# List by rows built beside the first gathers, weights loaded behind them, and four of six last-stage evictions on ScalarE

### What does this kernel compute?

```python
# attention over (4, 8, 576, 64): scores below their row's maximum minus tau are masked out
scores = scale * np.matmul(q, k.transpose(0, 1, 3, 2))
thresh = np.max(scores, axis=-1, keepdims=True) - tau
attn = softmax(np.where(scores >= thresh, scores, -1e9))       # with 1e-9 added to the sum
x = np.matmul(attn, v).transpose(0, 2, 1, 3).reshape(2304, 512)
# experts: each token goes to one of 8
logits = x @ w_gate                                            # (2304, 8)
expert_idx = np.argmax(logits, axis=1)
gate_w = softmax(logits)[np.arange(2304), expert_idx]
for e in range(8):
    mask = expert_idx == e
    out[mask] = gate_w[mask, None] * (np.maximum(x[mask] @ w1[e], 0.0) @ w2[e])   # 512 -> 1024 -> 512
# last stage
return (out @ w_a) * (out @ w_b) @ w_out                       # 512 -> 1536 -> 512
```

### What does the change do?

In routing, the matmuls, the copy and the buffer of the list by rows go away, and the digits that they use are kept. In the block after it TensorE makes that list ahead of the first transposes, and VectorE copies it out behind the table of experts. SyncE stores it, waits for the first gathers, and then loads the second expert's lower weights. In the last stage ScalarE evicts four of a tile's six banks, all in the next tile's chunk 0, and VectorE the other two at the end of that chunk. The digits of the list and those of the gate share a buffer. The core of the diff:

```diff
@@ routing @@
                 dve.wait_ge(s_inv, 1)
                 nc.vector.tensor_copy(places[:, :], place_ps[:, :])
-                dve.wait_ge(s_inv, 2)
-                nc.vector.tensor_copy(place_rows[:, :], place_rows_ps[:, :])
...
-                for t in range(TB):
-                    for v in range(2):
-                        last = nc.tensor.matmul(place_rows_ps[:, :], digits[:, t, v, :], lanes[:, t, :],
-                                                start=(t == 0 and v == 0), stop=(t == TB - 1 and v == 1))
-                last.then_inc(s_inv, 1)
@@ feed_forward: sync @@
-                sp.dma_start(places_dram.rearrange("(h q) o -> h (q o)", q=P), kept["place_rows"][:, :]).then_inc(s_stored, 16)
+                sp.wait_ge(s_prow, 1)
+                sp.dma_start(places_dram.rearrange("(h q) o -> h (q o)", q=P), place_rows[:, :]).then_inc(s_stored, 16)
+                sp.wait_ge(s_rows, 16 * GROUPS)
                 sp.dma_start(w_raw[:, 0:8, :], io["w"][1, :, 0:8]).then_inc(s_raw1, 16)
                 sp.wait_ge(s_table, 1)
                 sp.wait_ge(s_stored, 16)
@@ feed_forward: tensor @@
                     elif f == 0:
-                        pe.wait_ge(s_os, MS * n)
+                        pe.wait_ge(s_os_act, SCALED_BY_ACT * n)
+                        pe.wait_ge(s_os_dve, (MS - SCALED_BY_ACT) * n)
...
+                for t in range(TB):
+                    for v in range(2):
+                        last = nc.tensor.matmul(bank[5][0:COLS, 0:P], kept["digits"][:, t, v, :], kept["lane_hot"][:, t, :],
+                                                start=(t == 0 and v == 0), stop=(t == TB - 1 and v == 1))
+                last.then_inc(s_inv, 1)
                 transposes(0, (0, 1, 2, 3))
@@ feed_forward: scalar @@
+                def scaled(n, first, end):
+
+                    at_least(act, s_ost, 16 * MS * n)
+                    if n == 0 and first == 0:
+                        act.wait_ge(s_gate, 9)
+                    for s in range(first, end):
+                        act.wait_ge(s_o, MS * n + s + 1)
+                        nc.scalar.activation(out_sb[:, s, :], o_ps[s][:, :], ACT.Copy,
+                                             scale=gate[:, n * MS + s:n * MS + s + 1]).then_inc(s_os_act, 1)
...
+                    n, f = q // FC, q % FC
+                    if f == 0 and n:
+                        scaled(n - 1, 0, 2)
                     act.wait_ge(s_g, q + 1)
                     if q > 1:
                         multiplied_out(act, q - 2)
                     nc.scalar.copy(gh[q % 2][:, :], g[:, :]).then_inc(s_gh, 1)
+                    if f == 0 and n:
+                        scaled(n - 1, 2, SCALED_BY_ACT)
...
+                scaled(MTILES - 1, 0, SCALED_BY_ACT)
@@ feed_forward: vector @@
-                    if f == 1 and n:
-                        for s in range(3, MS):
-                            scaled(n - 1, s)
                     if q + 1 < STEPS:
                         for k in range(3):
                             chunk_lo(q + 1, k)
...
                     if f == 0 and n:
-                        for s in range(3):
-                            scaled(n - 1, s)
+                        scaled(n - 1)
...
                 expert_table()
+                dve.wait_ge(s_inv, 1)
+                nc.vector.tensor_copy(place_rows[:, :], bank[5][0:COLS, 0:P]).then_inc(s_prow, 1)
                 x_lo(0, range(KD))
@@ feed_forward: gpsimd @@
                     pool.wait_ge(s_gpart, 5)
+                    pool.wait_ge(s_inv, 1)
...
-                        pool.wait_ge(s_os, n * MS + s + 1)
+                        if s < SCALED_BY_ACT:
+                            pool.wait_ge(s_os_act, SCALED_BY_ACT * n + s + 1)
+                        else:
+                            pool.wait_ge(s_os_dve, (MS - SCALED_BY_ACT) * n + s - SCALED_BY_ACT + 1)
```

More of the change, by code:

```diff
@@ L72 @@
 SUMS = 7
+SCALED_BY_ACT = 4
 OPERANDS = ((0, 0), (1, 1), (5, 5), (4, 3), (3, 4), (6, 2), (2, 6))
@@ L692, in routing @@
     s_raw1, s_raw2, s_whi, s_wlo1, s_wlo2 = splits
-    lanes, high, ex, count, firsts, place_rows = (kept[k] for k in ("lane_hot", "high_hot", "gate_exp", "expert_count",
-                                                                    "expert_first", "place_rows"))
+    lanes, high, ex, count, firsts, digits = (kept[k] for k in ("lane_hot", "high_hot", "gate_exp", "expert_count",
+                                                                "expert_first", "digits"))
     with ExitStack() as ctx:
@@ L706, in routing @@
         place_ps = psum("place_ps", [P, COLS])
-        place_rows_ps = psum("place_rows_ps", [COLS, P])
         buf("kept_for_later", [P, KEPT])
@@ L722, in routing @@
         lo = buf("pos_low", [P, TB], BF16)
-        digits = buf("token_digits", [P, TB, 2, COLS], BF16)
         s_ones = sem("ones_ready")
@@ L840, in _ @@
                 nc.gpsimd.memset(ones[:, :], 1.0).then_inc(s_ones, 1)
-                nc.gpsimd.memset(digits[:, :, :, :], 0.0).then_inc(s_clear, 1)
+                nc.gpsimd.memset(digits[:, :, 0:2, :], 0.0).then_inc(s_clear, 1)
                 pool.wait_ge(s_clear, 1)
@@ L844, in _ @@
                 nc.gpsimd.tensor_tensor(
-                    digits[:, :, :, 0:TB], high[:, :, :].unsqueeze(2).broadcast_to([P, TB, 2, TB]),
+                    digits[:, :, 0:2, 0:TB], high[:, :, :].unsqueeze(2).broadcast_to([P, TB, 2, TB]),
                     rules[:, R_DIGITS:R_DIGITS + 2 * TB].rearrange("q (t v) -> q t v", v=2).unsqueeze(3)
@@ L883, in feed_forward @@
         y = part("y", work_at, y_at, P, KD, NT)
+        place_rows = part("place_rows", work_at, GROUPS * DM, COLS, P, dt=I32)
         even_ps, odd_ps = bank[0][:, 0:HT], bank[1][:, 0:HT]
@@ L926, in feed_forward @@
         s_next = sem("next_places_loaded")
+        s_inv = sem("places_inverted_by_rows")
+        s_prow = sem("place_rows_ready")
         s_stored = sem("ordered_tokens_stored")
@@ L952, in feed_forward @@
         s_o = sem("out_ready")
-        s_os = sem("out_scaled")
+        s_os_act = sem("out_scaled_by_scalar")
+        s_os_dve = sem("out_scaled_by_vector")
         s_turn = sem("pool_turn2")
@@ L1167, in _ @@
                 for t in range(TB):
-                    last = nc.tensor.matmul(gate_ps, kept["lane_hot"][:, t, :], kept["gate_digits"][:, t, :, :],
+                    last = nc.tensor.matmul(gate_ps, kept["lane_hot"][:, t, :], kept["digits"][:, t, :, 0:TB],
                                             start=(t == 0), stop=(t == TB - 1))
@@ L1314, in window, with scaled @@
                             chunk_lo(0, k)
[L1316 to L1322, removed]
+                def scaled(n):
+                    at_least(dve, s_ost, 16 * MS * n)
+                    for s in range(SCALED_BY_ACT, MS):
+                        dve.wait_ge(s_o, MS * n + s + 1)
+                        nc.vector.tensor_scalar(out_sb[:, s, :], o_ps[s][:, :], gate[:, n * MS + s:n * MS + s + 1], None,
+                                                ALU.mult).then_inc(s_os_dve, 1)
                 def chunk(q):
@@ L1438, in _ @@
                     chunk(q)
-                for s in range(MS):
-                    scaled(MTILES - 1, s)
+                scaled(MTILES - 1)
             @block.gpsimd
@@ L1477, in gate_digits @@
                     pool.wait_ge(s_gpart, 5)
+                    pool.wait_ge(s_inv, 1)
                     nc.gpsimd.tensor_tensor(
-                        kept["gate_digits"][:, :, :, :], kept["high_hot"][:, :, :].unsqueeze(2).broadcast_to([P, TB, 3, TB]),
+                        kept["digits"][:, :, :, 0:TB], kept["high_hot"][:, :, :].unsqueeze(2).broadcast_to([P, TB, 3, TB]),
                         parts[:, :, 0:3].unsqueeze(3).broadcast_to([P, TB, 3, TB]), ALU.mult).then_inc(s_ghot, 1)
@@ L1614, in program @@
         for name, shape, dt in (("lane_hot", [P, TB, P], BF16), ("high_hot", [P, TB, TB], BF16),
-                                ("gate_parts", [P, TB, 4], BF16), ("gate_digits", [P, TB, 3, TB], BF16),
+                                ("gate_parts", [P, TB, 4], BF16), ("digits", [P, TB, 3, COLS], BF16),
                                 ("gate_exp", [P, TB, E], F32), ("gate_sum", [P, TB], F32), ("gate2", [P, TB], F32),
                                 ("gate_rest", [P, TB], F32), ("begins", [1, E, WMAX], F32), ("exists", [1, E, WMAX], F32),
-                                ("place_rows", [COLS, P], I32), ("below", [1, MTILES, E * WMAX], F32), ("needed", [1, E], F32),
+                                ("below", [1, MTILES, E * WMAX], F32), ("needed", [1, E], F32),
                                 ("expert_count", [1, E], F32), ("expert_first", [1, E], F32), ("windows", [1, 3, E], F32),
```

### What does the profiler show before the change?

The page is one execution under the profiler, slowest core; times in us unless marked ns, Lnnn a source line. Parts: engine busy times, 40 slices in busy tenths (PEclk is TensorE's granted clock), DMA queues, the critical chain, the costliest instruction groups (busy, mean ns, idle before and its releaser), DMA issues.

```text
span 1056.7 us, 19383 instructions
## 1 busy us (share of the span) xinstructions
PE 965.1 (91%) x6596; PEld 844.0 (80%) x6597; DVE 684.5 (65%) x1242; ACT 508.3 (48%) x888; POOL 514.3 (49%) x376
## 2 busy tenths in 40 slices
PE   4899999999973998999998999999989989999995
PEld 3676666666642998999988889988979989889994
DVE  6888888888843233332344665878767877766663
ACT  5877777777750244444544433433324433324330
POOL 4444444544332705554437745656465655554432
PEclk9999999999995998999998999999999999999998
DMA  4131322232512424445555133221141211221201
GB/s 169 57 114 56 133 78 93 96 130 82 190 47 107 130 106 137 172 162 202 206 203 190 60 117 120 66 85 60 60 180 60 88 61 62 92 89 60 90 1 60
DMA packets 39281, 112.79 MB, mean 107 GB/s; under 512 B 9711, under 2 KB 23812, under 8 KB 35260
## 3 DMA queue, kind: packets, MB, share of 16 engines
q1 hardware_dynamic: 26172, 77.48, 21.1%
q0 software_dynamic: 7872, 28.53, 7.7%
q10 hardware_dynamic: 5184, 6.10, 1.7%
HBM read 97.36 MB, written 14.72 MB: 106 GB/s over the span
## 4 chain that ended last, share of the span: by engine, by line
PE 53%; DVE 4%; POOL 4%; issue 3%; DMA 2%; ACT 1%; ACTq 1%; SPq 0%; POOLq 0%; DVEq 0%
PE bank L1022 13%; PE bank L1024 13%; PE bank L1023 13%; PE bank L1155 5%; PE bank L1156 5%; PE bank L1157 5%; POOL weights_lo L1448 2%; PE bank L1091 1%; DMA weights_raw<-in_w 1%; DMA rows<-token_rows,ordered_token 1%; DVE out_weights_lo L1296 1%; DVE chunk_lo L1296 1%; DVE out_sb L1321 1%; POOL tile_sums L1522 1%; DMA next_window_tokens<-ordered_tokens 1%
## 5 line engine op out<-in xcount | busy, mean ns | idle before, releaser
L1022 PE MATMUL bank<-tile_hi,chunk_hi 128*128 128x384 f32 x504 | 171.5, 340 | 13.1 <-DVE sum L1339 12.3
L1024 PE MATMUL bank<-tile_hi,chunk_lo 128*128 128x384 f32 x504 | 170.2, 338 | 0.0
L1023 PE MATMUL bank<-tile_lo,chunk_hi 128*128 128x384 f32 x504 | 170.0, 337 | 0.0
L279 POOL TENSOR_TENSOR qk_lo<-raw_qk,qk_hi 128x704 fp32r<-128x704 f32 (+2 forms) x45 | 74.8, 1664 | 139.1 <-ACT qk_hi L511 139.1
L1301 DVE SCALAR_TENSOR_TENSOR h_lo<-bank,h_hi 128x270 fp32r<-128x270 f32 (+1 forms) x72 | 31.8, 453 | 148.5 <-ACT h_hi L1213 148.5
L490 ACT ACTIVATE exp<-scores,negmax_tau 128x576 f32<-128x576 f32 x144 | 103.3, 745 | 47.7 <-DVE negmax_tau L586 46.8
L586 DVE TENSOR_REDUCE negmax_tau<-scores 128x1 f32<-128x576 f32 x144 | 105.1, 755 | 21.7 <-PE scores L340 20.7
L1022 PEld LDWEIGHTS bank<-tile_hi,chunk_hi 128*128 128x128 f32 x504 | 94.8, 188 | 18.5 <-DVE sum L1339 15.2
L1533 POOL TENSOR_TENSOR chunk_sums<-chunk_raw 128x512 f32<-128x512 f32 x36 | 63.8, 1771 | 91.0 <-DVE chunk_lo L1296 79.0
L606 DVE SCALAR_TENSOR_TENSOR probs<-scores,thresh,exp 128x576 f32<-128x576 f32 x128 | 100.1, 815 | 7.2 <-DVE thresh L593 3.1
L1242 ACT COPY product<-bank 128x384 f32<-128x384 f32 x72 | 34.6, 481 | 143.5 <-PE bank L1024 143.5
(11 more groups left out here) (200 smaller groups left out, 2542.2 us busy)
## 6 DMA issues: line engine op xcount, KB each, us to landing
chunk_raw<-in_w SPq DMA_DIRECT2D x36, 768.0 KB, 4.3
weights_raw<-in_w SPq DMA_DIRECT2D x8, 2048.0 KB, 8.2
weights_raw<-in_w POOLq DMA_DIRECT2D x8, 2048.0 KB, 7.8
raw_qk<-in_qk SPq DMA_DIRECT2D x15, 1040.0 KB, 5.0
values<-in_vg SPq DMA_DIRECT2D x16, 392.0 KB, 3.1
tile_y<-ordered_yT SPq DMA_DIRECT2D x3, 1536.0 KB, 7.7
token_rows<-work SPq DMA_DIRECT2D x16, 256.0 KB, 2.5
ordered_yT<-y ACTq DMA_DIRECT2D x7, 540.0 KB, 3.8
```

The costliest lines, as they stand in the source:

```text
L279: nc.gpsimd.tensor_tensor(lo[b][:, c0:c1], raw[b][:, c0:c1], hi[b][:, c0:c1].bitcast(F32), ALU.subtract).then_inc(s_split, 1)
L1022: nc.tensor.matmul(out, wh, ah, start=first, stop=False)
L1023: nc.tensor.matmul(out, wh, al, start=False, stop=False)
L1024: return nc.tensor.matmul(out, wl, ah, start=False, stop=last)
```

### How fast was the old version?

| what | us |
|---|---|
| median of 3 runs | 1055.95 (1055.49 to 1058.48) |
| the profiled execution, its own time | 1058.38 |
| its span | 1056.7 |
| TensorE busy (PE) | 965.1 (91%) |
| VectorE busy (DVE) | 684.5 (65%) |
| ScalarE busy (ACT) | 508.3 (48%) |
| GpSimd busy (POOL) | 514.3 (49%) |
| TensorE's wait for the first gathered rows, at the start of the experts | 13.5 |
| TensorE's two waits for VectorE's sums between 757 and 793 us, around the first tile border of the last stage | 3.8 |

### What was predicted before the run?

TensorE was taken as nearly always busy in the expert stage, after waiting for its first rows. Gains of 7.9 us there and 3 us at tile borders, less about 1 us for hand-over, gave 1046 us, between 1041 and 1052.

### Did it help?

New time over old: 0.9936, so faster.

The changed kernel took 1050.79 us (median, 1049.1 to 1053.23) beside 1057.3 us of the kernel before in the same comparison: ratio 0.9936, 95% interval 0.9914 to 0.9959, or 6.8 us less. The prediction was 1046 us, 10 us less than the median it started from (1055.95 us). Single executions of one kernel differ by several us (the kernel before took 1050.93 to 1058.87 us in those beside the first four experiments), so a difference of a few us between two traces need not be that of the medians.

A forecast was written before the change was run, and what follows sets the result against it.

The forecast's parts named there:

- 7.9 us for routing: Start of the expert stage: first gathers issued about 3.9 us earlier and landing about 4 us faster, together 7.9 us.
- rough hand-over: About 1 us taken off the summed gain of 10.9 us; the prediction does not say where it falls.
- Gathers issued about 3.9 us earlier: End of routing: with the second list's matmuls and copy out of the block, first gathers start about 3.9 us earlier.
- Landing about 4 us sooner with the weights loaded behind: First expert gathers: loading the next 2 MB of weights behind them gives about 4 us more.
- The gain was to carry through the expert stage: Expert stage: the 7.9 us shift should carry through, since TensorE is nearly always busy there.
- Borders 3 us: Last stage, tile's second chunk: without VectorE's three evictions the first wait goes, about 1.5 us, twice, 3 us.
- The second wait at a border: Last stage, near the tile border: the second of two waits, with six stores on GpSimd, stays.
- At the end nothing was gained: End of the kernel: evictions already keep pace with TensorE and the stores set the time, so no gain.
- The way it could have failed: First window and after: second gathers and split weights late, TensorE waits, 1057 us; chances same 0.07, slower 0.04.

The follow-up runs named there:

- the first four experiments: Changed kernel with old buffer address, 0.9892; kernel before with the new evictions alone, 0.9967, or the moved address alone, 1.003; changed kernel with 96-row third gathers, 0.9867.

### Why was the prediction right, and its gain 3 us too large?

The prediction was 1046 us, between 1041 and 1052: a gain of 10 us, where 6.8 us were measured. The main cause of the gain is the earlier arrival of the first window's rows at the start of the experts. The routing part alone (the list by rows made later, the weights loaded behind the gathers), with the last stage's buffers where they were, took 6.1 us off (0.9942, 0.9922 to 0.9962); the four evictions on ScalarE alone took 3.5 us (0.9967, 0.9946 to 0.9988); and an unforeseen side effect, the last stage's buffers moved by 192 bytes, took 3 to 5 us back: the kernel before with that address change alone got slower by 3.2 us (1.0030, 1.0011 to 1.0049), and the whole change with the address put back was 11.4 us faster (0.9892) in place of 6.8 us (0.9936). Set beside the prediction's sum, 7.9 us for routing, 3 us for the evictions and 1 us off for a rough hand-over, the runs gave 6.1 us, 3.5 us and, for the address, 3.2 us off. Within the routing part the earlier issue and the shorter landing were not timed one without the other.

**Gathers issued about 3.9 us earlier: right.** The first gathers wait for the end of routing, and the prediction read from VectorE's idle time between the copies of the two lists how much earlier that end would come. From the first copy to the third gather's issue the trace has 8.08 us before and 4.05 us after.

**Landing about 4 us sooner with the weights loaded behind: the mis-sized term.** The prediction took the median landing of three gathers, 7.8 us beside the 2 MB load of the next weights against 4.1 us for the next three without one. TensorE waits for the last of the three, and that one went from 9.25 to 7.61 us, 1.6 us. The trace of before held this: of the first three gathers the third alone took 9.2 us, of the next three 7.1 us (DMA issues of 331.1 to 331.5 us and of 346.9 to 348.5 us), so like for like about 2 us were to be had:

```profile
rows<-token_rows,ordered_token POOLq DMA_INDIRECT x1, 9.2
...
rows<-token_rows,next_window_tokens POOLq DMA_INDIRECT x1, 7.1
```

The third takes 86 rows where the other two take 128, and it was slow with or without a load beside it: with 96 rows it landed 3.3 us after its issue, TensorE's wait fell from 7.2 to 2.9 us, and the kernel went from ratio 0.9936 to 0.9867, about 3 us more than that wait explains. The Trainium skill, page "DMA: Bandwidth & Descriptors", section "Why a DMA increments its semaphore by 16 and not by 1", says that a transfer is spread over the largest number of engines, up to 16, that divides the slowest dimension of both its access patterns; an estimate from that is 2 engines for 86 rows and 16 for 96. The trace agrees for 86: the gathers' queue used 13.8% of 16 engines, 2.2, from 327.9 to 334.2 us, around the third gather's tail; with 96 rows it used 39.8%, which shows more engines at work but not how many. A load that falls on that tail costs more: with the weights put back beside the gathers, but now behind the list's store, TensorE waited 4.4 us longer, and the kernel was as slow as before the change (0.9997). That is the price of a load on the tail; in the kernel before, the load was over when the tail began, and the third gather took only the 1.6 us longer.

**The gain was to carry through the expert stage: mostly it did.** The first expert matmul came 5.7 us earlier after allowing for the 0.30 us by which this execution was ahead, and the last stage's first `ab` (621.69 us before, 616.42 us after) 5.0 us. The second figure is rough: with the same expert stage, the kernel before takes 277.0 us between the two points and the one with only the address moved 274.1 us. At the start the granted clock stayed at half (1.2 GHz) for 6.2 us in place of 3.0 us, though TensorE was busy throughout (stretch, us, TensorE busy, granted clock, DMA share, GB/s), before:

```profile
344.67:347.67 3.00, 3.00 (x13) 0.50 0.39 101
347.67:352.00 4.33, 4.33 (x37) 1.00 0.29 77
```

and after:

```profile
338.70:345.00 6.30, 6.30 (x28) 0.51 0.41 144
345.00:352.00 7.00, 7.00 (x58) 1.00 0.30 90
```

A matmul of 270 columns starts 0.225 us after the one before it at half clock and 0.125 us at full, so 3.2 us more of half clock cost about 1.4 us. With the routing part alone the full clock was back by 343 us, so this is not a fixed price of the change.

**Borders 3 us: right.** With four of a tile's six evictions on ScalarE, VectorE has none left in the next tile's second chunk, and the prediction expected 1.5 us from that at each of the two tile borders. The waits there were 1.59 and 1.60 us before and are gone; the chunks that held them got shorter by 1.99 us and, at one address, 1.89 us, and the evictions alone were timed at 3.5 us. The second wait at a border stayed, as forecast: the chunk with it takes 13.99 us beside 14.24 us at the first border. At the end nothing was gained, as forecast: from the start of the last `ab` to the end the two traces take 19.9 us each.

**The missing term.** The prediction had no line for addresses: it counted the new and the removed buffers as work only. Their sizes set where the last stage's operands begin, and a chunk's products, 42 matmuls, went from 7.29 to 7.42 us in two of three tiles. Chunk 8, which also prepares the next tile, lost more, 12.27 to 13.16 us. There VectorE's splits ahead of the sum that TensorE needs took longer, 2.13 us in place of 1.56 us, and TensorE's wait for that sum grew from 0.6 to 1.4 us (before, then after):

```profile
706.34 1.56 DVE L1296 TENSOR_TENSOR chunk_lo<-chunk_raw,chunk_hi 128x512 fp32r<-128x512 f32 x2
...
702.02 2.13 DVE L1315 TENSOR_TENSOR chunk_lo<-chunk_raw,chunk_hi 128x512 fp32r<-128x512 f32 x2
```

It comes with the address, since the kernel before with the address alone has it too (13.17 us); why the splits take longer there was not tried.

**The way it could have failed.** The prediction named one: the second window's list, queued behind the 2 MB load, would bring its rows late and give all back. That list does come late: it is asked for at 338.03 us and the second gathers start at 343.05 us, only 1.4 us earlier than before. In the changed kernel's trace TensorE did not wait for them; with the routing part alone it waited 1.9 us, and from 356.0 to 359.4 us, right behind, the granted clock was at half (0.50). So the margin is nearly used up, but the feared loss of everything did not come.

### What carries over to other kernels?

Where several transfers release one wait, take the duration of the last, and look at its shape: a median over unequal ones hides it. When a diff changes the size of any kept buffer, look for what is allocated behind it, compare the period of an untouched inner loop before and after, and try the change with the old address first. Time the parts of a change apart: here a loss of 3 to 5 us hid inside a gain of about 10.

### What did the runs show of the hardware that was not expected?

The start of the moving operand in its partition changes the pace of matmuls whose shapes and clock are the same. With parts of a tile that begin 64 bytes above a multiple of 128 (the kernel before, evictions alone, both runs at the old address) a chunk takes 11.37 us; at a multiple of 128 (the changed kernel, the address alone) 11.51 us; 32 above one (the middle tile, in every run) 11.50 us. The cause was not tried further, and no other offsets were.

A gather of 96 rows landed 3.34 us after its issue, one of 86 rows in the same place 7.61 us, 4.3 us later.

A stretch of about 3 us at half clock, behind two TensorE waits of 1.6 and 2.3 us at a tile border, comes in some executions and not in others with the same waits. The kernel before has it at both borders (chunks 15 and 27 of 12.91 and 12.32 us), and so has the kernel with the address alone moved (13.14 and 12.69 us); with the routing part alone it shows at neither. Among the runs with one wait per border, of 2.3 us, it shows at both with the weights put back beside the gathers (granted clock 0.50 from 783.1 to 786.4 us and from 929.9 to 933.1 us), at the second with 96 rows (0.50 from 912.8 to 916 us; chunk 27 of 13.11 us), and at neither in the other three. What decides it stays open.
